# First attention pass: scalar-operand forms of the running maximum and sum, x loaded ahead of most weights, and w_in2 prepared behind the pass

**Trace summary.** One profiled execution on the slowest core, in us unless ns is written; L12 is line 12 of the kernel. 1 busy time (PEld: TensorE's weight loads), 2 busy tenths in 40 slices (PEclk: granted clock), 3 DMA queues, 4 the chain that ended last, 5 costly groups with the idle time before them and its releaser, 6 DMA issues.

```text
span 1029.4 us, 14927 instructions
## 1 busy us (share of the span) xinstructions
PE 998.5 (97%) x4984; PEld 841.0 (82%) x4984; DVE 804.6 (78%) x821; ACT 830.6 (81%) x1008; POOL 519.5 (50%) x274
## 2 busy tenths in 40 slices
PE   6789999999999999999999999999999999999987
PEld 4457888888888888888888888888888888888865
DVE  6766988877877787787778778878877887887775
ACT  3545888888888888888888888888888888888876
POOL 3202445555555555555555545555554555555546
PEclk9889999999999999999999999999999999999999
DMA  9600000000000000000000000000000000000000
GB/s 243 154 18 1 1 10 1 11 11 10 1 10 10 0 10 10 10 0 10 10 0 10 10 10 0 10 10 1 9 10 10 0 10 10 10 0 10 10 10 10
DMA packets 7634, 17.34 MB, mean 17 GB/s; under 512 B 824, under 2 KB 856, under 8 KB 7096
## 3 DMA queue, kind: packets, MB, share of 16 engines
q1 hardware_dynamic: 7416, 16.98, 6.3%
q10 hardware_dynamic: 192, 0.02, 0.0%
HBM read 10.61 MB, written 6.39 MB: 17 GB/s over the span
## 4 chain that ended last, share of the span: by engine, by line
PE 92%; DVE 3%; ACT 2%; issue 1%; POOL 1%; DMA 1%; SPq 0%; ACTq 0%; DVEq 0%; POOLq 0%
PE y_ps L325 17%; PE y_ps L326 17%; PE y_ps L327 17%; PE t_ps L503 8%; PE u_ps L326 8%; PE u_ps L327 8%; PE u_ps L325 8%; PE y_ps L491 1%; PE y_ps L416 1%; PE t_ps L341 1%; PE y_ps L368 1%; POOL gate_lo L944 1%; PE y_ps L528 1%; PE u_ps L352 1%; DMA x_nat<-in_x 1%
## 5 line engine op out<-in xcount | busy, mean ns | idle before, releaser
L944 POOL TENSOR_TENSOR gate_lo<-gate,gate_hi 128x960 fp32r<-128x960 f32 x207 | 468.2, 2262 | 427.7 <-ACT gate_hi L667 427.7
L873 DVE TENSOR_TENSOR gate<-u_ps,angle 128x960 f32<-128x960 f32 x205 | 236.9, 1156 | 99.0 <-ACT angle L636 98.7
L642 ACT ACTIVATE turns<-u_ps 128x960 int32<-128x960 f32 x206 | 200.3, 972 | 128.2 <-PE u_ps L327 128.2
L823 DVE SCALAR_TENSOR_TENSOR angle<-turns,u_ps 128x960 f32<-128x960 int32 x206 | 237.5, 1153 | 77.7 <-ACT turns L642 74.3
L840 DVE SCALAR_TENSOR_TENSOR relu_lo<-t_ps,relu_hi 128x960 fp32r<-128x960 f32 x204 | 234.8, 1151 | 4.5 <-ACT relu_hi L653 4.4
L636 ACT ACTIVATE angle<-angle 128x960 f32<-128x960 f32 x208 | 209.1, 1006 | 0.7 <-DVE angle L823 0.6
L667 ACT ACTIVATE gate_hi<-gate 128x960 fp32r<-128x960 f32 x207 | 208.8, 1009 | 0.8 <-PE y_ps L327 0.5
L653 ACT ACTIVATE relu_hi<-t_ps 128x960 fp32r<-128x960 f32 x204 | 198.0, 971 | 5.3 <-PE t_ps L503 5.3
L325 PE MATMUL y_ps<-gate_hi,wo_hi 128*128 128x480 f32 x414 | 157.1, 379 | 5.1 <-POOL gate_lo L944 4.3
L325 PE MATMUL u_ps<-y_hi,wi_hi 128*128 128x480 f32 x412 | 157.8, 383 | 1.6 <-DVE gate L873 1.6
L325 PE MATMUL y_ps<-relu_hi,wo_hi 128*128 128x480 f32 x418 | 158.7, 380 | 0.2
(11 more groups left out here) (133 smaller groups left out, 920.8 us busy)
## 6 DMA issues: line engine op xcount, KB each, us to landing
out<-out_stage SPq DMA_DIRECT2D x26, 240.0 KB, 2.4
x_nat<-in_x SPq DMA_DIRECT2D x12, 480.0 KB, 18.9
wo<-in_moe_w_out SPq DMA_DIRECT2D x1, 1024.0 KB, 13.0
w_raw<-in_moe_w_in SPq DMA_DIRECT2D x1, 1024.0 KB, 23.1
wi<-in_moe_w_in SPq DMA_DIRECT2D x1, 1024.0 KB, 19.6
w_raw<-in_moe_w_out SPq DMA_DIRECT2D x1, 1024.0 KB, 4.8
x_nat<-in_x SPq DMA_DIRECT2D x2, 240.0 KB, 3.4
ind<-in_inducing ACTq DMA_DIRECT2D x1, 16.0 KB, 2.8
```

What stands on the lines that cost most here:

```text
L642: act.activation(turns[:, c.ring], u_banks(c), ACT.Identity, bias=0.25).then_inc(turns_set, 1)
L823: dve.scalar_tensor_tensor(out=angle[:, c.ring], in0=turns[:, c.ring], scalar=0.25, in1=u_banks(c), op0=ALU.subtract, op1=ALU.subtract).th ...
L873: dve.tensor_tensor(gate_of(e), u_banks(e), angle[:, e.ring], ALU.mult).then_inc(gate_set, 1)
L944: pool.tensor_tensor(lo[:, 0:n], gate_of(g)[:, 0:n], hi[:, 0:n], ALU.subtract).then_inc(gate_lo_set, 1)
```

**Timings so far.**

| what | us |
|---|---|
| time, median of 3 runs (lowest to highest) | 1031.69 (1031.28 to 1032.45) |
| span of the profiled execution | 1029.4 |
| PE busy in the span | 998.5 (97%) |
| DVE, ScalarE (ACT), GpSimd (POOL) busy | 804.6, 830.6, 519.5 |
| PE busy in 0 to 14, 14 to 27, 27 to 41, 41 to 56 us | 8.97, 8.62, 13.38, 8.99 |
| PE busy in 70 to 110 us, a stretch of 40 us | 38.55 |
| ScalarE's rounding of a quarter of w_in2 | 1.08 |
| load of w_out2 (1024 KB), issue to landing | 4.8 |

**Reference program.**

```python
def mab(q, kv):
    s = scale * (q @ kv.transpose(0, 2, 1))
    s = s - s.max(-1, keepdims=True)
    a = np.exp(s)
    a /= a.sum(-1, keepdims=True) + 1e-09
    return a @ kv
h = mab(I, x)            # 32 inducing points attend to all of x
x = mab(x, h)            # every token attends to the 32 rows of h

h = x @ w_in;  g = np.maximum(h, 0.0) + alpha * np.minimum(h, 0.0);  x = g @ w_out
h = x @ w_in2; g = h * np.cos(h);                                    out = g @ w_out2
```

**Modification.** The updates of neg_max and run_sum become tensor_scalar operations whose second operand is a per-partition scalar. The load of w_out is issued after chunk 8 of x instead of after chunk 4, and that of w_in2 after all of x and w_in instead of after chunk 7. ScalarE's rounding of w_in2 moves from the last chunks of the pass to between the operations that prepare the first tile, and GpSimd's subtraction for its low half moves behind the attention weights of the first two tiles.

```diff
--- before.py
+++ after.py
@@ sync
             for i in range(1, NT // XT):
                 sp.dma_start(x_nat[...], x_tok[...]).then_inc(x_in[i], 16)
-                if i == 4:
+                if i == 8:
                     sp.dma_start(wo1[:], w_out.rearrange("(p b) c -> p b c", b=FB)).then_inc(wo1_in, 16)
-                if i == 7:
-                    sp.dma_start(w2_raw[:], w_in2).then_inc(wi2_in, 16)
             sp.dma_start(wi1[:], w_in).then_inc(wi1_in, 16)
+            sp.dma_start(w2_raw[:], w_in2).then_inc(wi2_in, 16)
@@ scalar, in the loop over the chunks
-                if i == NC - 5:
-                    act.wait_ge(wi2_in, 16)
-                if NC - 5 <= i < NC - 1:
-                    w_in2_hi(4 * (i - NC + 5))
@@ scalar, behind the pass
+            act.wait_ge(wi2_in, 16)
+            w_in2_hi(0)
+            w_in2_hi(4)
             second_copy(0)
+            w_in2_hi(8)
             point_weights_hi(0)
+            w_in2_hi(12)
             point_weights_hi(1)
             second_exp(0)
@@ vector
                     dve.wait_ge(neg_max_set, c)
-                    dve.scalar_tensor_tensor(out=neg_max[:, c + 1:c + 2], in0=chunk_max[:, c:c + 1], scalar=-SCALE,
-                                             in1=neg_max[:, c:c + 1], op0=ALU.mult, op1=ALU.min).then_inc(neg_max_set, 1)
+                    dve.tensor_scalar(neg_max[:, c + 1:c + 2], chunk_max[:, c:c + 1], -SCALE, neg_max[:, c:c + 1],
+                                      ALU.mult, ALU.min).then_inc(neg_max_set, 1)
@@ vector
                 dve.wait_ge(run_sum_set, c)
-                dve.scalar_tensor_tensor(out=run_sum[:], in0=run_sum[:], scalar=decay[:, c:c + 1],
-                                         in1=chunk_sum[:, c:c + 1], op0=ALU.mult, op1=ALU.add).then_inc(run_sum_set, 1)
+                dve.tensor_scalar(run_sum[:], run_sum[:], decay[:, c:c + 1], chunk_sum[:, c:c + 1],
+                                  ALU.mult, ALU.add).then_inc(run_sum_set, 1)
@@ gpsimd
             pool.tensor_tensor(wo1_lo[:], wo1_prod[:], wo1_hi[:], ALU.subtract).then_inc(wo1_lo_set, 1)
-            pool.wait_ge(wi2_hi_set, 4)
-            pool.tensor_tensor(wi2_lo[:], w2_raw.rearrange("c (p b) -> c b p", b=FB), wi2_hi[:], ALU.subtract
-                               ).then_inc(wi2_lo_set, 1)
             weights_of_a(At(0, 0, 0, 0))
             lo_of_a(At(0, 0, 0, 0))
             weights_of_a(At(0, 1, 0, 0))
             pool.wait_ge(at_tr, 1)
             lo_of_a(At(0, 1, 0, 0))
+            pool.wait_ge(wi2_hi_set, 4)
+            pool.tensor_tensor(wi2_lo[:], w2_raw.rearrange("c (p b) -> c b p", b=FB), wi2_hi[:], ALU.subtract
+                               ).then_inc(wi2_lo_set, 1)
```

**Effect.** The edit saved 0.99% of the run time.

The changed kernel took 1023.41 us (median of 4 runs, 1018.98 to 1025.51), against 1032.07 us (1031.28 to 1033.24) for the kernel before: ratio 0.9901, 95% interval 0.9886 to 0.9916. The profiled execution took 1024.34 us, with a span of 1022.6 us, 6.8 less than before.

The account below looks back on a forecast made before the run. The prediction took PE's matmuls to bound the kernel, except in the first pass, held up by single 128x1 DVE operations. Its terms, -4.3 - 5.1 - 1.0 + 1.7 = -8.7 us, gave 1023.0 us, range 1019.5 to 1027.0.

Parts of the forecast that it names:

- Scalar-operand forms pass beside GpSimd: First pass: neg_max and run_sum steps with one tensor input and a per-partition scalar take 0.2 us beside GpSimd's long operations.
- The transposes of the last chunk come 4.3 us earlier: First pass: nine chunks at 2.47 us each take 22.2 us instead of 26.5, if x arrives in time: -4.3 us.
- 5.1 us from the stall, 1.0 from the clock less ScalarE's roundings: First pass's 5.32 us DVE operation becomes 0.2: -5.1; behind it, clock gives 2.5 back, two roundings cost about 1.5: -1.0.
- The late w_out2 load costs 1.7: ScalarE's relu at 76.06 us waits about 3 us for w_out2, landing near 78.6, half of it hidden: +1.7 us.

**Why the prediction was right, and where its terms were wrong.**

The forecast was 1023.0 us. The median was 1023.41, and 1021.38 in four further runs, both inside the forecast range. The mechanism was right: DVE steps on one value per partition, which before had waited for GpSimd's long operations, now pass beside them. That the first median came within 0.4 us is partly luck, as the terms below show.

**The main cause.** The changed kernel gains because the last but one of the updates of the running maximum no longer takes 5.3 us, to the end of GpSimd's subtraction of w_in2. From the last chunk's transposes to h, the product of the first attention, it took 15.35 us before and 8.44 us after: 6.9 us less, more than the whole change of span (6.8 us). 5.1 us of it are the stall; the remaining 1.8 go with TensorE's clock: before, PE was idle for 5.1 us, and from 48 us on the granted clock was at half, 1.2 GHz; in the changed kernel it was full over this whole stretch. Three kernels lose this stall, each by a part of the change, and gained the same within their intervals: with the scalar-operand forms alone 1025.59 us, with only the order of loads and weight work 1025.61, with only the w_in2 work moved 1025.92. In the first of them the w_in2 subtraction still ran beside the last two updates, which took 0.21 us each. The parts overlap in this stall and are no plain sum: forms and order alone gained 0.77% and 0.73%, both together 0.99% and 1.24% in two sets of runs.

**"Scalar-operand forms pass beside GpSimd": right.** They took 0.21 and 0.27 us inside GpSimd operations of 4.5 and 5.6 us, where forms with two tensor inputs in SBUF were held for up to 5.3 us. The Trainium skill (SBUF — State Buffer, Who interferes with whom) states this for DVE instructions with one SBUF input outside the two-port modes; here the traces agree. The operation's name is not the reason: with the old forms put back into the changed kernel, the update of run_h, a scalar_tensor_tensor with one of its two tensors in PSUM, took 0.35 us, and the next one, with both in SBUF, 3.33 us, to the end of the GpSimd subtraction that ran beside both.

**"The transposes of the last chunk come 4.3 us earlier": wrong, and the step that failed.** The row at 14.51 us was taken for chunk 3, and is chunk 4 (PE's rows of transposes begin at 4.00, 7.31, 10.06, 12.02 and 14.44 us, and the last, chunk 12, is at 41.05 in the chain of waits). At 2.47 us a chunk that would leave 6.8 us to gain, not 4.3. Then x did not come in time: chunk 9, queued behind w_out, was waited for until 30.45 us, 3.2 us of idle PE, and the mean clock was 0.67 over the next 5 us. It came to 1.6 us in that profile and to 3.8 in a second one, in which the wait was 1.6 us and the clock stayed. The early stalls beside w_out's preparation had covered waits for x: with the forms alone the last chunk came 1.3 us later than before. With w_out loaded behind all of x it came 5.7 us earlier than before, which confirms the cause, though the time did not fall (1023.66 us), because a 128x32 DVE scaling then waited 2.6 us for GpSimd.

**"5.1 us from the stall, 1.0 from the clock less ScalarE's roundings": right in the first, too small in the second.** The prediction took 2.5 us back from the clock and put 1.5 against it for two roundings of w_in2 on ScalarE, 6.1 in all. Up to the second tile's attention weights it was 7.6: 6.9 up to h, and 0.7 from there (10.34 us against 11.04). So 2.5 came back beside the stall, and the roundings cost nothing that shows: from h to those weights it took 10.34 us with them and 10.28 with the forms alone, without them. Where the clock stayed full, with only the w_in2 work moved, the same stretch took 9.19 us; some 1.1 us were thus left to gain.

**"The late w_out2 load costs 1.7": right in kind.** ScalarE waited 4.8 us for it, and the stretch from the second tile's weights to GpSimd's first gate subtraction grew by 1.4 us in one profile and 1.0 in the other. Without that load it was 0.3 us longer than before.

**Not foreseen: 1.2 us lost in the drain.** The changed kernel was 7.96 us ahead at 998 us and 6.8 us from 1005 on, as the clock was at 0.68 over 4 us there. The profile of before and three of the others had no fall of the clock before their last gate subtraction; the two of the changed kernel and the one with w_out loaded behind all of x had it between 994 and 1002 us, and the one with the order alone a later one, at 1012 to 1016 us. What decides it stays open.

In terms of the first profile: 1.6 (transposes) + 6.9 (to h) + 0.7 (to the second tile's weights) - 1.4 (late load) + 0.1 (tiles) - 1.2 (drain) = 6.7 us, the span's 6.8 but for rounding; the forecast's terms give 8.7. The medians also differ by 8.7, and here luck comes in: the profiled execution of before is at the low end of its kernel's times and that of the changed kernel (1024.34 us) above its median, so the profiled spans differ by 1.9 us less than the medians, just what the terms lack against the forecast. How much the moved loads add to the forms is not settled: medians say 2.2 and 4.2 us, seven of the eight runs of the changed kernel lie below all four of the forms alone, but the intervals of the ratios overlap.

**What to carry to other kernels.**

Before counting several stalls of one kind, look at what each of them covers: stalls that sit on top of a late load are worth nothing, and the one at the end of a pass, with no load behind it, can be worth nearly all. Give small DVE steps that can meet a long GpSimd operation the form with one tensor input: alone it was worth 7.9 us here. Then look for what is still held, here the 128x32 scaling, as it is the next to wait when the schedule tightens. A weight load put in the middle of a data stream delays the chunk behind it: behind w_out, chunk 9 was waited for until 30.45 us, and with w_out behind all of x its transposes began at 27.88 us without a wait. The idle time costs more than itself when the clock falls after it: 3.2 us of waiting were followed by three chunks that took 1.5 us more than at the full clock.

**What the runs showed of the hardware.**

- A scalar_tensor_tensor of 128x1 with two tensors in SBUF was held to the end of a GpSimd operation that ran beside it, for up to 5.32 us; one of 128x128 with a tensor in PSUM took 0.35 us beside the same operation that held the next step for 3.33 us.
- With w_out loaded behind all of x, a tensor_scalar of 128x1 passes beside GpSimd (0.26 us) while one of 128x32, 1 us later and under the same GpSimd operation, takes 2.80 us, to its end. The Trainium skill (VectorE: DVE Perf Modes, What auto-detection actually checks) says that the engine picks a two-port mode by the shape when a single source and the destination are in SBUF; the traces fit that, but show no mode.
- Waits of PE for a chunk of 2.7, 3.2 and 3.4 us were followed by a stretch at half clock, in which eight transposes took 1.70 to 1.86 us instead of 1.04; after waits of 1.6 and 0.8 us none followed. In the changed kernel's second profile the chunks ahead of the wait ran 0.9 us later and chunk 9 came 0.6 us earlier than in the first, and the last chunk began 2.15 us earlier. That this is also why the kernel's times spread over 6.5 us is likely, as they go with the mean granted clock, but not shown.
- The clock also fell behind a stretch without a long wait: near 49 us in the changed kernel, where PE had been busy for 3.37 us of 45 to 50 us. With only the w_in2 work moved it did not fall there.
